# Keys turned behind the rows, and fp32 factors for the first three chunks, in a kernel with a recurrent layer and two expert stages

## The edit

Three edits. First, in the main loop the keys are turned at `f % 4 == 2`, behind the rows, and the added state is made at `f % 4 == 3`, behind the turned rows; the copies that belong to them on ScalarE and VectorE move one step later. Second, for the three chunks of the first half the scores and the turned keys are copied to whole fp32 tiles, in the room of both fp16 parts, and multiplied with fp32 values, one matmul instead of three; their low parts (`att_low`, `low_k`, `v_low`) and the high part of the values are no longer made, and the semaphores that these raised are raised once at the start. The first `attend` goes ahead of the gate columns. Third, the high part of the first half of `w_in` is made in two pieces, the first of them ahead of `turned_x` of the third chunk, the second behind it; the numbers of later waits on `hi_done` are shifted.

```diff
         pend = sb("pend", [128, NC, NP], F32)
-        ktok_h = sb("ktok_h", [128, NP * 128], F16)
-        ktok_l = sb("ktok_l", [128, NP * 128], F16)
-        att_h = sb("att_h", [128, H, C], F16)
-        att_l = sb("att_l", [128, H, C], F16)
+        ktok = sb("ktok", [128, 2 * NP * 128], F16)
+        ktok_h, ktok_l = ktok[:, 0:NP * 128], ktok[:, NP * 128:2 * NP * 128]
+        ktok_whole = ktok[:, :].bitcast(F32)
+        att = sb("att", [128, 2 * H * C], F16)
+        att_h, att_l = [att[:, i * H * C:(i + 1) * H * C].rearrange("p (h t) -> p h t", h=H) for i in range(2)]
+        att_whole = att[:, :].bitcast(F32).rearrange("p (h t) -> p h t", h=H)
         c_sb = sb("c_sb", [128, NC, H], F32)
...
                     sp.sem_inc(sp_went, 1)
-                    sp.wait_ge(vl_done, m - 2)
+                    if m < 2 * NC:
+                        sp.wait_ge(y_ready, UP + m - 2)
+                    else:
+                        sp.wait_ge(vl_done, m - 2)
                     sp.sem_inc(sp_went, 1)
...
                 pool.sem_inc(raised, UP)
+            pool.sem_inc(vl_done, NC)
             pool.memset(pad_rows[:, 0:TOKC], 0.0)
...
             row_weights(0, 0, 0)
-            v_low(0, 0, 0)
             decayed_k(0, 0, 2)
...
             diagonal(0, 0, 0)
-            v_low(0, 0, 1)
             row_products(0, 0, 1)
...
             diagonal(0, 0, 1)
-            v_low(0, 0, 2)
             row_products(0, 0, 2)
...
                 act.sem_inc(raised, UP)
+            act.sem_inc(vh_done, NC)
 
...
                 act.activation(v_sb[:, c, :], v_sb[:, c, :], ACT.Copy, scale=VS).then_inc(v_scaled, 1)
-                if not (isinstance(m, int) and m < NC):
-                    act.wait_ge(y_ready, UP + m - 2)
+                if m < NC:
+                    return
+                act.wait_ge(y_ready, UP + m - 1)
                 act.wait_ge(v_scaled, m + 1)
...
                     act.wait_ge(y_ready, UP + n)
-                act.activation(att_h[:, 4 * a:4 * a + 4, :], heads(tile), ACT.Copy, scale=QS
+                act.activation((att_whole if n < NC else att_h)[:, 4 * a:4 * a + 4, :], heads(tile), ACT.Copy, scale=QS
                                ).then_inc(att_h_done, 1)
...
                 act.wait_ge(dz_ready, UP + m)
-                act.activation(ktok_h[:, :], tile[:, :], ACT.Copy, scale=KS).then_inc(kth_done, 1)
+                act.activation((ktok_whole if m < NC else ktok_h)[:, :], tile[:, :], ACT.Copy, scale=KS).then_inc(kth_done, 1)
 
...
                 act.activation(gcol[0:NE, q * 512:(q + 1) * 512], b_gc[0:NE, :], ACT.Copy).then_inc(gc_copied, 1)
+
+            def w_in_high_part(part):
+                act.wait_ge(wide_in[0], 16)
+                fs = slice(part * FF // 4, (part + 1) * FF // 4)
+                act.activation(first_w_in(0, wih)[:, :, fs], wide[0].rearrange("p (k n) -> p k n", k=KD)[:, :, fs],
+                               ACT.Copy, scale=WIS).then_inc(hi_done, 1)
 
...
             turned_x(0, 0, 1, b_o[0])
+            w_in_high_part(0)
+            turned_x(0, 0, 2, b_o[2])
+            w_in_high_part(1)
             decayed_state(0, 0, 2)
-            w_in_high(0)
-            turned_x(0, 0, 2, b_o[2])
             gate_cols_copy(1)
...
                                 late_cols_copy()
-                            if f % 4 == 0 and f > 0 and update(nh, c):
+                            if f % 4 == 1 and f > 3 and update(nh, c):
                                 turned_k(nb, nh, c, b_s)
...
                                 turned_x(nb, nh, c, b_y)
-                                if c + 1 < NC and update(nh, c + 1):
-                                    decayed_state(nb, nh, c + 1)
+                            if f in (8, 12) and update(nh, f // 4 - 1):
+                                decayed_state(nb, nh, f // 4 - 1)
                             if start and f == 6:
...
                 dve.sem_inc(raised, UP)
+            dve.sem_inc(att_l_done, 2 * NC)
+            dve.sem_inc(kt_evac, NC)
             dve.memset(prod[:, :, :, 0], G)
...
                 fs = slice(part * FF // 4, (part + 1) * FF // 4)
-                dve.wait_ge(hi_done, (1, 4)[i])
+                dve.wait_ge(hi_done, (1 + part, 5)[i])
                 dve.scalar_tensor_tensor(out=first_w_in(i, wil)[:, :, fs],
...
                                 att_low(nb, nh, c, 1, b_y)
-                            if update(nh, c):
-                                low_k(nb, nh, c, b_s)
                         if f % 4 == 1 and f > 3:
...
                             if update(nh, c):
-                                state(nb, nh, c, b_s)
+                                low_k(nb, nh, c, b_s)
                         if start and f == 6:
...
                             low_x(nb, nh, c, b_y)
+                            if update(nh, c):
+                                state(nb, nh, c, b_s)
                         if not start and f == 10:
...
             inverses(0, 0, 2)
-            att_low(0, 0, 0, 0, b_s)
-            att_low(0, 0, 0, 1, b_y)
-            low_k(0, 0, 0, b_o[1])
             mask(0, 0, 1, 0, b_hid[0])
...
             state(0, 0, 0, b_o[1])
-            att_low(0, 0, 1, 0, b_hid[0])
-            att_low(0, 0, 1, 1, b_hid[1])
-            low_k(0, 0, 1, b_o[1])
             y_rows(0, 0, 0, b_o[2])
...
             low_x(0, 0, 0, b_o[2])
-            att_low(0, 0, 2, 0, b_s)
-            att_low(0, 0, 2, 1, b_y)
-            low_k(0, 0, 2, b_o[1])
             low_x(0, 0, 1, b_o[0])
...
             y_rows(0, 0, 2, b_o[2])
+            low_x(0, 0, 2, b_o[2])
             state(0, 0, 2, b_o[1])
-            low_x(0, 0, 2, b_o[2])
             decays(0, 1, 0, b_y[:, 0:C])
...
 
-                pe.wait_ge(kt_evac, UP + 5 * b + NC * half + c + 1)
+                m = 5 * b + NC * half + c
+                if m < NC:
+                    pe.wait_ge(kth_done, m + 1)
+                else:
+                    pe.wait_ge(kt_evac, UP + m + 1)
                 for p in range(NP):
                     at, ps, ns = tile[:, 96 * p:96 * p + 96], slice(p * 128, (p + 1) * 128), slice(96 * p, 96 * p + 96)
+                    if m < NC:
+                        last = pe.matmul(at, ktok_whole[:, ps], v_sb[:, c, ns], start=True, stop=True)
+                        continue
                     pe.matmul(at, ktok_h[:, ps], vh[:, c, ns], start=True, stop=False)
...
                 n, earlier_chunks = 6 * b + 3 * half + c, half + c > 0
-                pe.wait_ge(att_l_done, 2 * n + 2)
-                pe.wait_ge(vl_done, n + 1)
-                if update(half, c):
+                if n < NC:
+                    pe.wait_ge(att_h_done, 2 * n + 2)
+                    pe.wait_ge(v_scaled, n + 1)
+                else:
+                    pe.wait_ge(att_l_done, 2 * n + 2)
+                    pe.wait_ge(vl_done, n + 1)
+                if state_tile is not None and update(half, c):
                     state_add(b, half, c, state_tile)
...
                         at, ns = tile[:, D * hd:D * hd + D], slice(D * hd, D * hd + D)
+                        if n < NC:
+                            last = pe.matmul(at, att_whole[:, NP * i + p, :], v_sb[:, c, ns],
+                                             start=not earlier_chunks, stop=i == 1 or not earlier_chunks)
+                            continue
                         pe.matmul(at, att_h[:, NP * i + p, :], vh[:, c, ns], start=not earlier_chunks, stop=False)
...
                                     late_gate_cols()
-                                if f % 4 == 1 and update(nh, c):
-                                    pe.wait_ge(att_l_done, 2 * n + 1)
-                                    turn_k(nb, nh, c, b_s)
                                 if f % 4 == 2:
-                                    attend(nb, nh, c, b_y, b_s)
+                                    attend(nb, nh, c, b_y, None)
+                                    if update(nh, c):
+                                        turn_k(nb, nh, c, b_s)
                                 if f % 4 == 3:
...
                                     turn_x(nb, nh, c, b_y)
+                                    if update(nh, c):
+                                        state_add(nb, nh, c, b_s)
                         elif f == 4:
...
             scores(0, 0, 1, (b_hid[0], b_hid[1]))
+            attend(0, 0, 0, b_o[2], b_o[1])
             gate_cols(0, 0)
             gate_cols(0, 1)
-            attend(0, 0, 0, b_o[2], b_o[1])
             pe.wait_ge(st_done, 1)
```

More of the change, by code:

```diff
@@ L1120, in w_out_low @@
                 fs = slice(8 * i + 4 * part, 8 * i + 4 * part + 4)
-                dve.wait_ge(hi_done, (2, 6 + part)[i])
+                dve.wait_ge(hi_done, (3, 7 + part)[i])
                 dve.scalar_tensor_tensor(out=wol[:, fs, 0:DM],
@@ L1128, in gate_cols_low @@
             def gate_cols_low(i, tile):
-                dve.wait_ge(hi_done, (3, 5)[i])
+                dve.wait_ge(hi_done, (4, 6)[i])
```

## The computation

```python
for t in range(S):                                    # recurrence, state is [B, H, 48, 48]
    cur = einsum('bhd,bhe->bhde', u[None] * kt, vt)
    y[:, :, t] = einsum('bhd,bhde->bhe', rt, state + cur)
    state = wt[:, :, :, None] * state + einsum('bhd,bhe->bhde', kt, vt)
...
h = x @ w_in                                          # 384 -> 2048
g = maximum(h, 0) + alpha * minimum(h, 0)
x = g @ w_out                                         # 2048 -> 384
...
expert_idx = argmax(x @ w_gate, axis=1)               # 8 experts, 384 -> 1024 -> 384
out[mask] = gate_w[mask, None] * (maximum(x[mask] @ w1[e], 0) @ w2[e])
```

## Where the time went without the edit

| what | value |
|---|---|
| time, median of 3 runs | 759.95 us (759.77 to 761.17) |
| time of the profiled execution, its span | 760.99 us, 758.9 us |
| busy, whole span | PE 726.3 (96%), DVE 429.6, ACT 393.1, POOL 405.0 us |
| 0 to 20 us | PE 10.21, DVE 16.60, ACT 6.94, POOL 14.62 busy; granted clock 0.88; DMA share 0.90 |
| 20 to 40 us | PE 15.02, DVE 13.10, ACT 12.77, POOL 9.06 busy; granted clock 0.93; DMA share 1.02 |
| 40 to 60 us | PE 18.68, DVE 17.38, ACT 16.73, POOL 11.01 busy; granted clock 0.94; DMA share 0.16 |
| 110 to 150 us (main loop) | PE 38.74, DVE 28.33, ACT 31.07, POOL 31.67 busy of 40 |
| 200 to 250 us (main loop) | PE 49.56, DVE 33.16, ACT 34.09, POOL 42.12 busy of 50 |
| 400 to 450 us (main loop) | PE 50.00 busy of 50 |

### Its profile

One profiled execution on the slowest core, in us unless ns is written; L12 is line 12 of the kernel. 1 busy time (PEld: TensorE's weight loads), 2 busy tenths in 40 slices (PEclk: granted clock), 3 DMA queues, 4 the chain that ended last, 5 costly groups with the idle time before them and its releaser, 6 DMA issues.

```text
span 758.9 us, 17816 instructions
## 1 busy us (share of the span) xinstructions
PE 726.3 (96%) x6751; PEld 508.7 (67%) x6751; DVE 429.6 (57%) x930; ACT 393.1 (52%) x825; POOL 405.0 (53%) x403
## 2 busy tenths in 40 slices
PE   4799999999999999999999999998999999999996
PEld 3446656666666666666666676566788788788784
DVE  8689757766676686666776654636333233333331
ACT  3685677767767767767857764542122122122210
POOL 7546597788779779779778776352111111111111
PEclk9999999999999999999999999999999999999999
DMA  8926656555557563672761447983799767766773
GB/s 320 412 108 204 200 196 217 181 184 179 189 182 263 185 214 117 213 250 89 246 223 71 167 153 251 371 310 131 244 413 415 289 210 223 265 234 224 249 252 120
DMA packets 42695, 170.09 MB, mean 224 GB/s; under 512 B 5198, under 2 KB 13136, under 8 KB 37104
## 3 DMA queue, kind: packets, MB, share of 16 engines
q1 hardware_dynamic: 30160, 108.18, 40.9%
q10 hardware_dynamic: 8928, 50.55, 19.2%
q0 software_dynamic: 3520, 10.17, 3.4%
HBM read 132.34 MB, written 37.33 MB: 224 GB/s over the span
## 4 chain that ended last, share of the span: by engine, by line
PE 63%; POOL 12%; DVE 8%; issue 7%; ACT 5%; DMA 4%; SPq 0%; ACTq 0%; POOLq 0%; DVEq 0%
PE bank L1918 5%; PE bank L1920 5%; PE bank L1919 5%; PE bank L1773 5%; PE bank L1884 5%; PE bank L1885 5%; PE bank L1886 5%; PE bank L1775 5%; PE bank L1774 5%; PE bank L1764 4%; PE bank L1761 4%; PE bank L1762 4%; POOL act_buf L622 3%; POOL arena L616 3%; DVE arena L1087 2%
## 5 line engine op out<-in xcount | busy, mean ns | idle before, releaser
L622 POOL TENSOR_TENSOR act_buf<-act_buf 128x384 f16<-128x384 f32 x128 | 119.4, 933 | 115.6 <-ACT act_buf L840 114.9
L1331 DVE SCALAR_TENSOR_TENSOR act_buf<-neg,slope,bank 128x384 f32<-128x384 f32 x128 | 77.9, 610 | 104.3 <-ACT neg L833 104.0
L715 POOL DMA_INDIRECT out_dram<-neg,dest x28 | 27.6, 986 | 201.4 <-DVE neg L1581 201.4
L1773 PE MATMUL bank<-arena,act_buf 128*128 128x392 f16 x384 | 126.5, 329 | 0.1
L1761 PE MATMUL bank<-xh,arena 128*128 128x384 f16 x384 | 125.5, 328 | 0.9 <-DVE arena L1077 0.9
L1775 PE MATMUL bank<-arena,act_buf 128*128 128x392 f16 x384 | 126.3, 329 | 0.0
L1774 PE MATMUL bank<-arena,act_buf 128*128 128x392 f16 x384 | 126.3, 329 | 0.0
L1762 PE MATMUL bank<-xl,arena 128*128 128x384 f16 x384 | 125.5, 328 | 0.0
L1884 PE MATMUL bank<-shared,arena 128*128 128x128 f16 x672 | 114.1, 219 | 1.7 <-DVE shared L1507 1.7
L833 ACT ACTIVATE neg<-bank 128x384 f32<-128x384 f32 x128 | 62.3, 487 | 101.9 <-PE bank L1764 100.9
L1886 PE MATMUL bank<-shared,arena 128*128 128x128 f16 x672 | 114.1, 219 | 0.0
(11 more groups left out here) (190 smaller groups left out, 1549.1 us busy)
## 6 DMA issues: line engine op xcount, KB each, us to landing
arena<-expert_split ACTq DMA_DIRECT2D x28, 1536.0 KB, 7.6
arena<-w_exp_dram SPq DMA_DIRECT2D x32, 768.0 KB, 5.9
expert_split<-arena SPq DMA_DIRECT2D x32, 768.0 KB, 4.2
arena<-expert_split SPq DMA_DIRECT2D x9, 1536.0 KB, 9.9
arena<-rk_in_dram SPq DMA_DIRECT2D x24, 512.0 KB, 6.9
arena<-rk_tok_dram SPq DMA_DIRECT2D x24, 384.0 KB, 4.4
arena<-w_dram SPq DMA_DIRECT2D x24, 256.0 KB, 5.9
shared<-route_rows ACTq DMA_DIRECT2D x31, 197.0 KB, 2.5
```

The costliest lines, as they stand in the source:

```text
L622: pool.tensor_tensor(gl[:, f % 4, :], gf[:, f % 4, :], gh[:, f % 4, :], ALU.subtract).then_inc(gl_done, 1)
L1773: pe.matmul(at, gh[:, f % 4, ts], woh[:, f, :], start=(f == 0), stop=False)
```

## Measured

New time over old: 1.0078, so slower.

The kernel after takes 766.54 us (median of 5 runs, 765.02 to 768.26) against 759.95 us (5 runs): 1.0078 times the time, interval 1.0066 to 1.009. It is slower by 6.6 us, where 6 us less was forecast.

A forecast was written before the change was run, and what follows sets the result against it. TensorE, 96% busy, was taken to bound the kernel, so only its idle time could be won: 759.95 - 3.5 (prologue) - 2.5 (main loop) = 754.0 us, range 750.5 to 757.5.

The forecast's parts named there:

- The prologue gives 3.5 us.: Prologue of about 40 us: GpSimd and ScalarE waits of 5.3 us go; 3.5 taken, as inputs may land late.
- Matmuls outside these waits cost the same.: TensorE, whole kernel: matmuls outside the prologue and main-loop waits were claimed to cost the same, so no term was added.
- The main loop gives 2.5 us, and I expect no new wait.: Main loop: TensorE's waits for low parts shrink, worth up to 4.1 us, 2.5 taken; later state brings no new wait.
- The strongest way to a slower time: Main loop: scores wait for later state, over 0.4 us in some twenty chunks, 8 us against 6, 762 us; slower 0.06.

## Review

### Why the prediction was wrong

The measured loss of 6.6 us has two causes of like size, some 4 us each, against some 1.5 us won. One is ScalarE's order: with the two copies that the change had put too far back in its list moved ahead again, the kernel took 762.34 us instead of 766.54. The other is the edit to fp32 factors: with it undone as well, the kernel took 758.70 us. Against the kernel before in the same batch of runs these are 2.7 us more and 1.5 us less. The prediction subtracted the waits that went, 3.5 us in the prologue and 2.5 in the main loop, and priced neither what the moved work came to stand behind nor what the new matmuls cost.

**"The prologue gives 3.5 us."** The waits named were there and went (3.04 us of GpSimd, 0.91 us of low part, half of the 2.66 us w_in copy). But the first matmul of the MLP started at 39.64 us instead of 40.14, and VectorE's first MLP step came 2.4 us later, not earlier. Two terms were missing: the fp32 matmuls, told next, and this one. The diff puts the third chunk's decayed state behind both w_in pieces on ScalarE. From the third chunk's rows to the first MLP step it is 10.31 us instead of 7.27; with the decayed state ahead of the pieces, 8.14. The timed runs of that one move alone do not show it (767.21 us, spread over 6 us; the profiled one lost as much to late constants and to a stretch at half clock); with the other move they do. The row that could have told, in the chain before: the decayed state was copied directly ahead of the w_in copy, and the next half's scan stood behind the state in VectorE's list.

```profile
32.23 1.05 ACT st_dec L778 x4
33.29 2.66 ACT arena L815
```

**"Matmuls outside these waits cost the same."** This sentence is wrong. At the full granted clock an fp32 product of 128x128 by 48 or 96 columns took 0.22 us of TensorE; its three fp16 products took 0.075 us with 48 columns and 0.125 with 96. The difference comes to 4.7 us for the 24 row products and 12 state products of the three chunks, an estimate from the distances between their starts. They lie on the chain from 17 us on, once GpSimd's and VectorE's waits are gone, so TensorE became the bound of the prologue. What the saved waits gave and the products took can be seen with both of ScalarE's copies moved ahead: with fp32 factors the first chunk's rows were on VectorE 2.2 us earlier (22.38 against 24.53 us), and from there to the third chunk's rows it took 13.6 us against 10.5, so these came 0.9 us later. (The execution with fp16 factors was at half clock for 3.4 us before its first rows, so the 2.2 us are not the saved waits alone.) The fp32 edit alone made the kernel 2.3 us slower (762.49 against 760.23).

Counting instructions misleads: one fp32 product stands for three fp16 ones, but it runs as two pairs of weight load and matmul, and each weight load of 128x128 takes 192 ns against 96 in fp16. The lines (ns min/median/max, first and last start), first of the kernel with both moves and fp32 factors:

```profile
L1750 PEld LDWEIGHTS bank<-arena,att x48: 192/192/192, 18.3 to 35.4; 128*128 128x128 f32 x48
```

and of the one with fp16 factors:

```profile
L1740 PEld LDWEIGHTS bank<-arena,att_h x24: 95/96/127, 20.4 to 33.9; 128*128 128x128 f16 x24
```

The Trainium skill, in "TensorE: Matmul & The Clock Gate", section "Weight-path perf modes — Fast Weight Load (FWL) and DoubleRow", says that the fast weight load is on for 128 weights only when the type is not FP32; the doubled load agrees. Its "FP8 and Floating Point Precision", section "TensorE Precision Notes", counts four passes for true FP32; the trace shows two instruction pairs a product, and no run here shows passes within one.

**"The main loop gives 2.5 us, and I expect no new wait."** The mechanism held, the size did not. The wait for the keys' low part fell from 5.0 to 0.5 us, and what stayed is the wait for the scores' low part, 0.4 us in each of five halves, as argued. But only 0.56 us was won from the third half to the last, since 2.9 of the 5.0 us had been waits of the prologue and the first half: a total over the whole span was spread over the loop. The second half gives another 0.56 us with the loop's edit alone, so 1.1 us in all.

And a new wait did come, in the first half alone. There the next chunk's decayed keys stand in step 5 and wait 3.4 us for GpSimd, and the turned keys had moved from step 4 to just behind them. The low keys, the state, and through VectorE's list two MLP steps came later: steps 4 to 7 lost 3.15 us. The same edit alone on the kernel before gave 762.63 us against 759.64, with the first half longer by the same 3.26 us; with the one copy moved ahead, 0.55.

**A part of the fp32 edit's cost lies far behind the prologue.** In the second half TensorE waits for the scan of the next chunk's decays, which waits for a load of `w`. Before, the wait is 0.9 us:

```profile
PE bank L1761 <- DVE arena L1077: 0.9, 1, 0.9
```

It is 0.9 to 1.1 us in the three kernels with fp16 factors and 1.7 to 2.2 in the five with fp32, and the half became longer by about as much. So the 3.6 us between the two kernels with both moves are not the prologue's products alone: of the 2.7 us between their profiled executions, 1.1 lie there. What makes the load late is open; what is seen of it is told below.

**The strongest way to a slower time** was named as scores that wait 0.4 us for the later state in each of twenty chunks. They did wait for the state, once, 2.1 us in the first half's step 4. It was the right suspicion at the wrong place: the state's own place in TensorE's list was harmless in the regular halves, and harmful where another engine's list differs from them.

Not settled: the fp32 factors cost 2.3 us alone and 3.6 us beside the two moves. The longer products are seen in the trace, and so is the wait in the second half; what share late constants and the clock, both told below, have in the timed runs was not tried. "fp32 factors" is here the whole second edit, with its low parts left out and the first rows ahead of the gate columns; these were not taken apart.

### What to carry to other kernels

When work moves later, read the list of every engine that has a part in it, and above all in the stage whose list is irregular: ask what it now stands behind. Waits summed over the whole span must be cut by stage before they are priced. One fp32 matmul in place of three fp16 ones was no saving for these small moving tiles (0.22 us against 0.075 and 0.125); it can pay only where TensorE is still off the chain after the waits have gone. A profile of one execution shows where a change acts; for what it is worth, compare stretches between two events in several traces, and look at the clock in them.

### What the runs showed of the hardware

- The width of the moving tile did not count for small fp32 products: with 48 and with 96 columns the instructions started 0.111 us apart, two to a product, at full clock. In fp16 it did: 0.025 us apart with 48 columns, 0.042 with 96.
- The same prologue code ran at different granted clocks in different executions. Before, the clock was at half (1.2 GHz) from 15.3 to 22.1 us, behind two waits of TensorE's of 1.2 and 1.7 us; with the loop's edit alone, whose prologue is the same, it was full up to 28.6 us and at half from there to 32.0, and the third chunk's rows were on VectorE at 35.1 us instead of 37.7. A single profile of the prologue is uncertain by some 2.5 us; the stretch from the third chunk's rows to the MLP and the first half's steps agreed to 0.03 us wherever their code was the same.
- The second half's wait for the scan, 1.7 to 2.2 us with fp32 factors, was followed in two of five executions by 3.4 us at half clock, within 0.4 us of its end; these two took 1.3 to 1.5 us more in that half than the two others with the loop's edit. With waits of 0.9 to 1.1 us there, in the three kernels with fp16 factors, the clock stayed full.
- In all five kernels with fp32 factors TensorE's first matmul waited for the last part of `u_rep` until 7.2 to 9.7 us, in all three with fp16 factors the constants were no hold, and it started at 5.7 us. Nothing in the edit touches that load, and its issue came only 0.1 us later. The cause is open.
- A load of `w` in the second half took 6.8 to 7.2 us to land in all five kernels with fp32 factors, and 6.0 to 6.1 in all three with fp16. In all five a packet of 16 KB of the instruction queue, 0.94 to 0.96 us long, began 3.0 to 3.5 us after that load's issue; in the three others only packets of 8 KB, of 0.3 us, fell into the load's time. That they coincide is seen; that one delays the other was not tried.
